# Two of four head pairs take their products with the inverse as corner products in a chunked delta-rule kernel

**Trace summary.** One profiled execution on the slowest core, in us unless ns is written; L12 is line 12 of the kernel. 1 busy time (PEld: TensorE's weight loads), 2 busy tenths in 40 slices (PEclk: granted clock), 3 DMA queues, 4 the chain that ended last, 5 costly groups with the idle time before them and its releaser, 6 DMA issues. The chain is left out here.

```text
span 1060.1 us, 28043 instructions
## 1 busy us (share of the span) xinstructions
PE 1008.5 (95%) x11748; PEld 883.5 (83%) x11748; DVE 522.3 (49%) x1109; ACT 375.6 (35%) x735; POOL 364.0 (34%) x275
## 2 busy tenths in 40 slices
PE   3899999999999999789999999998999999999998
PEld 3788888888888888669999999997788888888987
DVE  5567667775677765354444443442433333323332
ACT  3556566565566666122222222221312121212110
POOL 4545376554535342133564552634301010100000
PEclk9899999998999999689999999999999999999999
DMA  9222222221222120234542445322201010100000
GB/s 302 100 57 60 58 75 66 67 67 50 65 68 67 51 60 17 95 130 172 179 171 92 149 154 171 134 90 82 60 30 34 26 37 22 37 30 8 23 8 30
DMA packets 58044, 84.66 MB, mean 80 GB/s; under 512 B 28880, under 2 KB 52944, under 8 KB 55376
## 3 DMA queue, kind: packets, MB, share of 16 engines
q1 hardware_dynamic: 52272, 46.89, 14.3%
q0 software_dynamic: 5664, 36.18, 9.9%
HBM read 61.62 MB, written 21.43 MB: 78 GB/s over the span
## 5 line engine op out<-in xcount | busy, mean ns | idle before, releaser
L1159 PE MATMUL hb<-early,last_h 128*128 128x512 f32 x648 | 206.0, 399 | 0.5 <-DVE early L1303 0.5
L1159 PEld LDWEIGHTS hb<-early,last_h 128*128 128x128 f32 x648 | 120.4, 189 | 28.3 <-DVE early L1303 0.9
L1159 PE MATMUL hb<-early,last_l 128*128 128x512 f32 x324 | 128.4, 396 | 0.0
L750 POOL TENSOR_TENSOR n_base<-n_kb_a,cf 128x512 f16<-128x512 f32 x24 | 30.4, 1268 | 167.8 <-DVE n_kb_a L600 167.8
L610 DVE TENSOR_TENSOR p<-bank,cf 128x512 f16<-128x512 f32 x96 | 66.2, 690 | 36.0 <-PE bank L379 34.9
L552 ACT CAST t<-bank 128x512 f16<-128x512 f32 x96 | 56.5, 588 | 66.4 <-PE bank L372 66.1
L1196 POOL DMA_INDIRECT rows<-y_sorted,idx x24 | 24.5, 1022 | 155.1 <-PE ob L1227 151.8
L1159 PE MATMUL ob<-wo_h,early 128*128 128x384 f32 x288 | 75.1, 339 | 0.0
L1083 POOL TENSOR_TENSOR late<-w_raw,late 128x3072 fp32r<-128x3072 f32 x8 | 54.5, 6811 | 59.8 <-DVE late L1023 59.5
L1159 PEld LDWEIGHTS hb<-early,last_l 128*128 128x128 f32 x324 | 61.0, 188 | 14.8
L992 ACT CAST ht_h<-ht_bank 128x512 fp32r<-128x512 f32 x56 | 32.9, 587 | 109.4 <-PE ht_bank L943 55.4
(11 more groups left out here) (173 smaller groups left out, 2205.4 us busy)
## 6 DMA issues: line engine op xcount, KB each, us to landing
w_raw<-w POOLq DMA_DIRECT2D x14, 1536.0 KB, 7.7
kq_t<-qh SPq DMA_DIRECT2D x24, 256.0 KB
y_sorted<-y_sb SPq DMA_DIRECT2D x31, 192.0 KB, 1.9
x_in<-x_sorted SPq DMA_DIRECT2D x29, 192.0 KB, 2.5
k_raw<-kt_in SPq DMA_DIRECT2D x24, 192.0 KB, 2.4
v_in<-vh SPq DMA_DIRECT2D x24, 192.0 KB
k_own<-kh SPq DMA_DIRECT2D x24, 192.0 KB, 2.4
out<-o_sb SPq DMA_DIRECT2D x24, 192.0 KB, 1.8
```

Source lines behind the costliest of these rows:

```text
L1159: ins = pe.matmul(out, a[x], b[y], start=first and i == 0, stop=last and i == 2, skip_group_check=True)
```

**Old kernel.**

- median of 3 runs: 1061.64 us (1056.43 to 1076.32)
- the profiled execution: 1061.8 us, span 1060.1 us
- mean granted clock of TensorE: 0.979
- TensorE (PE) busy: 1008.5 us, 95%
- weight loads (PEld) busy: 883.5 us, 83%
- VectorE (DVE) busy: 522.3 us, 49%
- ScalarE (ACT) busy: 375.6 us, 35%
- GpSimd (POOL) busy: 364.0 us, 34%

**Computes.**

```python
# q, k, v: (4, 8, 768, 48), beta: (4, 8, 768)
k_n = k / (np.linalg.norm(k, axis=-1, keepdims=True) + 1e-06)
state = np.zeros((B, H, D, D), dtype=np.float32)
for t in range(S):
    kt, vt, bt = (k_n[:, :, t], v[:, :, t], beta[:, :, t, None])
    y[:, :, t] = np.einsum('bhd,bhde->bhe', q[:, :, t], state)
    v_old = np.einsum('bhde,bhd->bhe', state, kt)
    state = state + bt[:, :, :, None] * np.einsum('bhd,bhe->bhde', kt, vt - v_old)
...
# then x (3072, 384): out[mask] = gate * relu(x[mask] @ w1[e]) @ w2[e]   for each expert e
# then max(x @ w1, x @ w2, x @ w3) @ w_out
```

**Modification.** For the pairs 0 and 1 the product with the inverse is made of two matmuls, one for each head: 64x64 weights in one corner of the array, 64 rows and 48 columns of `rhs`, without the zeros beside them. Head 0's result goes where it went; head 1's goes to partitions 64 to 127, to columns 400 to 495 of the same bank. The pairs 2 and 3 stay as they were. ScalarE copies head 0 as before, head 1 of the pairs 2 and 3 in a second copy and head 1 of the pairs 0 and 1 in a third one; the semaphore counts the first and the third.

```diff
+    APART, ASIDE = 2, X + 2 * E
...
-                for p in range(NP):
+                for p in range(APART):
+                    for hh, s in enumerate(half):
+                        to = out[0:C, W * p:W * p + D] if hh == 0 else out[C:P, ASIDE + D * p:ASIDE + D * p + D]
+                        pe.matmul(to, t_inv[st][s, NP * e + p, :], rhs[st][s, p, hh, :], start=p == 0 and hh == 0, stop=True,
+                                  skip_group_check=True)
+                for p in range(APART, NP):
                     ins = pe.matmul(out[0:C, W * p:W * p + W], t_inv[st][:, NP * e + p, :], rhs[st][:, p].rearrange("q h d -> q (h d)"),
-                                    start=p == 0, stop=True, skip_group_check=True)
+                                    start=False, stop=True, skip_group_check=True)
                 ins.then_inc(z_done[st], 1)
...
-                for hh in range(2):
-                    act.copy(z[st][half[hh], :, hh, :], by_head[0:C, hh]).then_inc(z_out[st], 1)
+                act.copy(z[st][half[0], :, 0, :], by_head[0:C, 0]).then_inc(z_out[st], 1)
+                act.copy(z[st][half[1], APART:NP, 1, :], by_head[0:C, 1, APART:NP])
+                act.copy(z[st][half[1], 0:APART, 1, :],
+                         yb[st][C:P, ASIDE:ASIDE + APART * D].rearrange("q (p d) -> q p d", d=D)).then_inc(z_out[st], 1)
```

**Predicted.** The prediction took TensorE to bound the attention: 9.6 us gained over 48 steps, about four given back through ScalarE's later copies, so 5.6 us off the end. Predicted 1056 us, between 1050 and 1064; within 2% 0.96.

**Effect.** The kernel now needs 2.1% more time.

| | before | changed |
|---|---|---|
| median | 1064.73 us (4 runs) | 1086.02 us (1079.56 to 1089.96, 4 runs) |
| ratio | | 1.0214, 95% interval 1.0166 to 1.0262 |
| the profiled execution, its span | 1061.8 us, 1060.1 us | 1079.56 us, 1077.9 us |
| last copy of y_t (end of the attention) | starts at 446.5 us | starts at 466.2 us |

The forecast was 1056 us, some 5.6 us less than before. The changed kernel is 2.1% slower instead; by the interval, whether it is more than 2% stays open. Some executions are slower than others whatever the kernel: the medians here are of all runs, the ratios leave such slow ones out. In the two traces the attention ends 19.7 us later, and what follows takes no longer (613.6 us before, 611.7 us after). So the whole loss arose where the change acts.

What follows compares the result with a forecast made beforehand.

Steps and rivals of the forecast that it cites:

- its only gain, 9.6 us on TensorE: Attention's products with the inverse: 0.20 us less TensorE time in each of 48 steps, 9.6 us at most.
- the gap of 0.31 us: TensorE gap at 253.71 us in the attention, taken as the kind that arises when work waits for ScalarE's copies behind z.
- TensorE sets the pace, so what it saves comes off the end: Attention: TensorE busy 87 to 88 of every 90 us; later stages start when it is through, so 5.6 us comes off.
- A pair of corners costs 0.10 us, a z step 0.60 us instead of 0.80 us: Four-matmul product with the inverse: two corners stream side by side, so a step takes 0.40 + 0.20 us, 0.20 us less.
- The third copy costs 0.15 us in a step and gives back four microseconds: ScalarE's copies of z: 0.15 us more per step, 7 us in all; later copies give back about four of 9.6 us.
- It could end slower if the corners did not overlap and ScalarE held TensorE up, at 1067 us: Attention rival: no TensorE gain, 0.15 us more waiting in nearly every step, about 1067 us; slower by over 2% got 0.02.

**Why the prediction was wrong.**

The forecast was 1056 us, between 1050 and 1064 us. Measured were 1086.0 us, against 1064.7 us before. Two steps of the forecast failed: its only gain, 9.6 us on TensorE, came out as a loss of 1.6 us, and its sum had no term for the supply of TensorE's instructions, which made most of the loss.

**The main cause.** The change makes a step of the attention 1544 TensorE instructions long instead of 1512. TensorE's program is read in blocks of 256 instructions; 1512 is 5.91 blocks and 1544 is 6.03. So the edges of the blocks, which before moved through the step by 24 instructions each time, now move by 8 and stay at nearly the same place, and here two of them stayed where the read of the next block comes too late. TensorE then stops in the middle of a group until 1.2 to 1.6 us after the read has landed: eight stops of 0.9 to 2.5 us, 13.0 us in all between 58 and 420 us, against five with 6.1 us before. The granted clock was down at 1.2 GHz behind most of them, for 30.7 us against 10.2 us. By an estimate from the records that TensorE started in these stretches, the two together make 17 of the 19.7 us by which the attention ends later. Proof that the edges decide is that 64 tiny matmuls ahead of the changed kernel (128 instructions, half a block) brought it from 1086 us to 1059.5 us, 0.9984 of the kernel before (0.9942 to 1.0026), while 128 of them (256 instructions, a whole block, which puts the edges back) left it at 1080.0 us, 1.0147 (1.0071 to 1.0224). The trace of the kernel before already held such stops (idle time of TensorE put down to "issue", up to 1.3 us long). The forecast did not ask what they were: the gap of 0.31 us that it took for one of ScalarE's making is marked "issue" too, though it does not lie at a block edge.

**"TensorE sets the pace, so what it saves comes off the end."** Half right. The attention does follow TensorE, but an undisturbed step takes 32.82 us before and 32.85 us in the changed kernel with its block edges moved by half a block. There was nothing to come off.

**"A pair of corners costs 0.10 us, a z step 0.60 us instead of 0.80 us."** This is the failed term of the sum. A z step went from 0.805 to 0.839 us. That the two corners run side by side was right: their records start 7 ns apart. The sizes were wrong. A pair of records follows the next after 59 ns, where 48 columns scaled from the Gram products (112 ns for 128) would be 42 ns; a pair of corners leaves two of them, so it costs 0.118 us and not 0.10 us. The full product that it replaces was taken at 0.20 us, a quarter of the whole group. But inside the group its two records take 83 ns each, 0.165 us; the rest is what the group spends at its start (133 ns between the first two records) and at its end (176 ns to the next group), and that does not shrink with the columns. And a corner product followed by a full one costs a pause: 148 ns from the last corner record to the first full one, and again 133 ns between the first two full ones. So the gain in the sum, 9.6 us over 48 steps, was a loss of 1.6 us. What the forecast left out is the start of the group and the change from one shape to another inside it.

**"The third copy costs 0.15 us in a step and gives back four microseconds."** The size was right: 231 and 234 ns for the two halves in place of 312 ns. With the copy split alone, and TensorE's program untouched, the kernel took 1065.1 us against 1062.8 us, ratio 1.0058 (1.0013 to 1.0104). Its share is at most about half of the loss by that interval, and with the edges moved the whole change, third copy included, is at 0.9984. The four microseconds that the forecast let it give back lie inside this interval.

**"It could end slower if the corners did not overlap and ScalarE held TensorE up, at 1067 us."** The side was right and the mechanism wrong: the corners did overlap, and what grew was not TensorE's waiting for ScalarE but idle time put down to "issue". With the edges moved the change is worth nothing measurable (0.9984, 0.9942 to 1.0026). The range ended at 1064 us because no term of the sum could cost more than some microseconds; the length of the program was not among the terms.

**The blocks.** The Trainium skill, "Runtime: NRT & Kernel Launch", section "Instruction fetch mechanics", says that an engine's program streams in blocks of 16 KiB, 256 instructions, and that crossing one is mostly hidden. The first agrees with the trace (16384 bytes for 256 records); the second does not hold here: crossings cost up to 2.5 us in the changed kernel, and the choice of place 20 us in all.

**What stays open.** Why the read starts so late at this place. At the first of the two places it began 600 to 640 instructions into the step where TensorE stopped, and at about 410 in other steps. All eight reads behind the long stops began within 0.4 us of the end of a load of q (1024 packets of 256 bytes). But with these loads left out the changed kernel still stopped at the same edges, and took 1078.4 us against 1067.0 us for the kernel before without them. Increments of a semaphore in the kernel before, 8 in each z step, gave a step of 1544 instructions with the edges at the same places too, and only two long stops, 1064.8 us in all. So the place of the edge is not enough without the late read; why it came early there is not known, as the increments also pace TensorE otherwise (a z step took 1.28 us). That the clock fell because of the stops was not tried by itself; it is read from their order in time, and one of the six falls had no stop close before it.

**What to carry to other kernels.**

In an unrolled program like this one, count the instructions of the busiest engine for one period against 256: near a whole number of blocks the edges hardly move, and a bad place, if there is one, is met in many periods. Before judging a small change by its time, run it again with half a block of harmless instructions ahead; here that moved it by 20 us, and the change itself by nothing. And when matmul shapes are mixed in one short group, price the passage from one shape to the other, not only the columns.

**What the runs showed of the hardware.**

- Every stop of TensorE over 0.7 us in the steady part (60 to 400 us) of the changed kernel lay at a block edge: records before the stop, mod 256, were 193 each time, and it resumed 1.2 to 1.6 us after the 16 KB read (0.9 to 1.5 us long) had ended.
- Where the read began at the same place in every step (1329 to 1341 records in) and the edge came nearer by 8 records each time, the stop grew from nothing, with 100 records or more between them, to 1.23 us with 59.
- Two f32 corner products (64x64 weights, 48 columns) overlap: records start 7 ns apart, a pair every 59 ns; the records of full products with 128x64 weights and 96 columns follow each other every 83 ns, but the first two of a group after 133 ns. From the last corner record to the first full one 148 ns passed.
- A semaphore increment on TensorE's queue between matmuls is not free: in a row they came 0.15 us apart, 128 of them delayed the start by 12 us, while 64 small f16 matmuls (128 instructions) moved the first copy of y_t only from 68.2 to 71.1 us.
